# Adding the attention mask in VectorE instead of TensorE in seven of 36 steps

**Profile.** One profiled execution on the slowest core, in us unless ns is written; L12 is line 12 of the kernel. 1 busy time (PEld: TensorE's weight loads), 2 busy tenths in 40 slices (PEclk: granted clock), 3 DMA queues, 4 the chain that ended last, 5 costly groups with the idle time before them and its releaser, 6 DMA issues.

```text
span 1060.8 us, 17543 instructions
## 1 busy us (share of the span) xinstructions
PE 1050.3 (99%) x5821; PEld 876.1 (83%) x5822; DVE 346.0 (33%) x700; ACT 356.3 (34%) x827; POOL 391.3 (37%) x307
## 2 busy tenths in 40 slices
PE   9999999999999999999999999999999999999998
PEld 7999768888888888888888887988888888888886
DVE  6789851112221112211112212433232332333221
ACT  5567452222222222222222222433343344334333
POOL 6223269695836437190634508821010010100000
PEclk9999999999999999999999999999999999999999
DMA  7658545849733324133332402230020002101001
GB/s 210 201 177 277 186 150 199 311 164 316 266 130 105 132 65 170 61 119 119 117 120 79 168 21 97 88 94 20 20 80 21 20 20 61 40 1 40 1 1 40
DMA packets 48994, 119.55 MB, mean 113 GB/s; under 512 B 6128, under 2 KB 11376, under 8 KB 48432
## 3 DMA queue, kind: packets, MB, share of 16 engines
q0 software_dynamic: 16688, 62.66, 17.4%
q1 hardware_dynamic: 18864, 32.36, 9.6%
q10 hardware_dynamic: 13392, 23.86, 6.6%
HBM read 86.61 MB, written 32.24 MB: 112 GB/s over the span
## 4 chain that ended last, share of the span: by engine, by line
PE 96%; ACT 2%; DVE 1%; DMA 1%; issue 0%; POOL 0%; ACTq 0%; SPq 0%; DVEq 0%; POOLq 0%
PE bank L1555 7%; PE bank L1557 7%; PE bank L1574 7%; PE bank L1572 7%; PE bank L1556 7%; PE bank L1573 7%; PE bank L1623 6%; PE bank L1625 6%; PE bank L1624 6%; PE bank L1616 6%; PE bank L1618 6%; PE bank L1617 6%; PE bank L1580 3%; PE bank L1323 3%; PE bank L1349 2%; PE bank L1539 2%
## 5 line engine op out<-in xcount | busy, mean ns | idle before, releaser
L506 POOL TENSOR_TENSOR Wl<-stage,Wh 128x2048 fp32r<-128x2048 f32 x36 | 165.8, 4605 | 3.0
L1196 DVE COPY y_out<-bank 128x512 f32<-128x512 f32 x41 | 28.3, 691 | 346.6 <-PE bank L1574 346.6
L1238 DVE SCALAR_TENSOR_TENSOR bank<-bank,square 128x512 f32<-128x512 f32 x72 | 50.3, 699 | 254.9 <-ACT square L872 254.9
L1555 PE MATMUL bank<-Wh,xT_h 128*128 x328 | 132.4, 404 | 0.9 <-issue 0.9
L1557 PE MATMUL bank<-Wh,xT_l 128*128 x328 | 128.4, 391 | 0.0
L1574 PE MATMUL bank<-Wh,hT_l 128*128 x328 | 128.0, 390 | 0.0
L1572 PE MATMUL bank<-Wh,hT_h 128*128 x328 | 127.8, 390 | 0.1
L1573 PE MATMUL bank<-Wl,hT_h 128*128 x328 | 127.7, 389 | 0.0
L1556 PE MATMUL bank<-Wl,xT_h 128*128 x328 | 127.7, 389 | 0.0
L840 ACT ACTIVATE hT_h<-bank 128x512 fp32r<-128x512 f32 x82 | 44.7, 596 | 246.1 <-PE bank L1580 246.1
L504 POOL CAST Wh<-stage 128x2048 fp32r<-128x2048 f32 x36 | 68.5, 1904 | 145.3 <-PE bank L1574 139.8
(11 more groups left out here) (236 smaller groups left out, 1739.6 us busy)
## 6 DMA issues: line engine op xcount, KB each, us to landing
stage<-w POOLq DMA_DIRECT2D x30, 1024.0 KB, 5.7
y_sorted<-y_out ACTq DMA_DIRECT2D x41, 256.0 KB, 2.1
x_in<-x_sorted ACTq DMA_DIRECT2D x37, 256.0 KB, 2.7
x_sorted<-gath_b SPq DMA_DIRECT2D x20, 256.0 KB, 4.3
v_ring<-vW SPq DMA_DIRECT2D x36, 128.0 KB, 4.0
x_rows<-x_blk SPq DMA_DIRECT2D x36, 128.0 KB, 3.1
x_sorted<-gath_a SPq DMA_DIRECT2D x17, 256.0 KB, 4.2
k_ring<-kT SPq DMA_DIRECT2D x8, 512.0 KB, 5.0
```

The lines of the kernel that those rows point to most:

```text
L506: nc.gpsimd.tensor_tensor(Wl[:, s, cols], stage[:, c % 2], Wh[:, s, cols], ALU.subtract).then_inc(w_ready, 1)
L1555: nc.tensor.matmul(H_ps[a][:], xT_h[:, u, k], high, start=(k == 0), stop=False)
```

**Old kernel.**

| quantity | value |
|---|---|
| median of three runs | 1062.96 us (1062.82 to 1063.3) |
| the profiled execution: its own time, its span | 1062.45 us, 1060.8 us |
| PE busy in the span | 1050.3 us (99%) |
| DVE, ACT, POOL busy in the span | 346.0, 356.3, 391.3 us |
| from 30 to 60 us, ten by ten: PE busy | 10.00, 10.00, 10.00 us |
| the same: DVE busy | 8.04, 7.67, 7.34 us |
| the same: ACT busy | 6.80, 5.68, 5.30 us |
| chain that ended last, by engine | PE 96%, ACT 2%, DVE 1%, DMA 1% |
| granted TensorE clock, mean of the span | 0.999 |

**Computes.**

```python
def _attn_ref(q, k, v):                        # batch 4, heads 8, seq 576, head_dim 64
    scores = scale * np.matmul(q, k.transpose(0, 1, 3, 2))
    rel = pos[:, None] - pos[None, :]
    mask = (rel >= 0) & (rel < 64)
    scores = np.where(mask, scores, -1000000000.0)
    scores = scores - np.max(scores, axis=-1, keepdims=True)
    attn = np.exp(scores)
    attn = attn / (np.sum(attn, axis=-1, keepdims=True) + 1e-09)
    return np.matmul(attn, v)
...
x = _moe_ref(attention, ...)                   # 2304 tokens, 512 wide, 8 experts of 1024, top 2
return _moe2_ref(x, w_in, w_out)               # 512 -> 2048 -> 512
```

**Change tried.** In the even steps 6 to 18, TensorE's mask product is left out and the first product of each score block starts its group. VectorE adds the mask to the finished scores in PSUM, signals itself through a semaphore and then takes the maxima. The copy of the transposed probabilities in these steps moves from VectorE to ScalarE, as it is already in steps 20 to 34.

```diff
-BY_SCALAR = (20, 22, 24, 26, 28, 30, 32, 34)
+MASKED_BY_DVE = (6, 8, 10, 12, 14, 16, 18)
+BY_SCALAR = (6, 8, 10, 12, 14, 16, 18, 20, 22, 24, 26, 28, 30, 32, 34)
...
+        def mask_of(s):
+            i = s // B
+            return mask_first if i == 0 else mask_odd if i % 2 else mask_even
...
                     dve.wait_ge(scored, s + 1)
+                    if s in MASKED_BY_DVE:
+                        scores = S_ps[s % CH][:].rearrange("p (j n) -> p j n", j=J)
+                        dve.wait_ge(const_ready, ODD_CONSTANTS if s // B % 2 else EVEN_CONSTANTS)
+                        nc.vector.tensor_tensor(scores, scores, mask_of(s)[:].unsqueeze(1).to_broadcast([P, J, P]),
+                                                ALU.add).then_inc(masked, 1)
+                        dve.wait_ge(masked, 1 + MASKED_BY_DVE.index(s))
                     nc.vector.tensor_reduce(negmax[:, s % 4], S_ps[s % CH][:].rearrange("p (j n) -> p j n", j=J),
                                             AX_X, ALU.max, negate=True).then_inc(max_found, 1)
...
-                mask = mask_first if i == 0 else mask_odd if i % 2 else mask_even
-                nc.tensor.matmul(S_ps[s % CH][:].rearrange("p (j n) -> p j n", j=J), ident_b[:],
-                                 mask[:].unsqueeze(1).to_broadcast([P, J, P]), start=True, stop=True)
+                added = s not in MASKED_BY_DVE
+                if added:
+                    nc.tensor.matmul(S_ps[s % CH][:].rearrange("p (j n) -> p j n", j=J), ident_b[:],
+                                     mask_of(s)[:].unsqueeze(1).to_broadcast([P, J, P]), start=True, stop=True)
...
                         mm = nc.tensor.matmul(S_ps[s % CH][:, P * j:P * j + P], heads,
-                                              k_ring[:, even:odd + 1:odd - even, b, Q * j:Q * j + Q], start=False,
-                                              stop=True, skip_group_check=True)
+                                              k_ring[:, even:odd + 1:odd - even, b, Q * j:Q * j + Q],
+                                              start=not added, stop=True, skip_group_check=added)
```

More of the change, by code:

```diff
@@ L319, in build @@
         v_loaded = [sem(f"v_loaded{b}") for b in range(B)]
+        masked = sem("masked")
         scored, max_found, bias_ready = sem("scored"), sem("max_found"), sem("bias_ready")
```

**After the run.** The edit hardly moved the run time (-0.15%).

| kernel | median | runs | ratio to before, 95% interval |
|---|---|---|---|
| before | 1063.57 us (1062.17 to 1064.79) | 14 | |
| changed | 1062.08 us (1060.51 to 1063.95) | 14 | 0.9985 [0.9978, 0.9992] |

The medians are 1.49 us apart; by the interval of the ratio the gain lies between 0.85 and 2.3 us. The runs of one kernel spread over more than that, so the place of the gain has to be read from the traces. The changed kernel's profiled execution took 1061.49 us with a span of 1059.9 us; before it was 1062.45 and 1060.8 us.

A forecast was written before the change was run, and what follows sets the result against it. TensorE was taken to bound the kernel from 30 to 60 us; seven mask products at 0.21 us sum to 1.5 us saved, the VectorE add and ScalarE copy not reaching TensorE: 1061.5 us, between 1060.8 and 1062.9.

The forecast's parts named there:

- its 1.5 us: On TensorE's path in the attention: seven mask products removed at 0.21 us each save 1.5 us, if nothing else becomes the limit.
- The price of one product: On TensorE: a mask product costs the 0.21 us to the first score product's start, though listed with 0.38 us.
- The first score product's weights: On TensorE: with the mask product gone their load has nothing to hide behind, so a little of 0.21 us may stay.
- The add and its delay: On VectorE: adding the mask to 128 x 512 PSUM elements takes 0.75 us with its semaphore and delays the bias by that.
- over 2 us of slack: Step 14: exponentials end near 46.9 us, and their transposes run only after step 16's scores, which start at 48.56 us.
- the rival in the prediction: Late bias pushes ScalarE's copies behind TensorE's need in seven steps: 5.3 us lost, 1066.7 us; slower by over 0.2% had chance 0.08.
- The copy on ScalarE: In the seven steps: the added copy takes 0.597 us, in time in which ScalarE waits for the bias.
- most of the 1.5 us: Behind the attention: the chain all starts from the attention's end, so most of the 1.5 us should survive.
- a transfer of expert weights: Behind the attention: a transfer with its own pace could swallow part; a shift in meeting could add or take some tenths.

**Why the prediction was right.**

**What made the kernel faster.** The main cause is the issue time of the seven mask products that TensorE no longer makes. Steps 5 to 20 of the attention, which hold all seven, went from 43.55 to 42.06 us, 1.49 us less, and the medians fell by 1.49 us (1063.57 to 1062.08, ratio 0.9985 [0.9978, 0.9992]). That the two agree to 0.01 us is luck, as the interval runs from 0.85 to 2.3 us. With the products put back and all the rest of the change kept, the kernel took 0.9997 [0.9988, 1.0006] of the time before, and steps 5 to 20 took 43.63 us. With only the copies moved to ScalarE, those steps took the same 43.55 us as before.

**The forecast time.** The prediction subtracted its 1.5 us from 1062.96 us, the median of three runs, and gave 1061.5. Over 14 runs the kernel before took 1063.57 us and the changed one 1062.08, so the forecast gain is borne out, and the time is off by the 0.6 us by which the three runs lay lower.

**The price of one product.** The prediction read it from the distance between two starts, 0.21 us, and not from the listed 0.38 us. It measured 0.213 us in the removal and 0.216 us where 14 products were added to the kernel before (46.58 for 43.55 us over steps 5 to 20; the timed runs said 3.1 us, ratio 1.0029 [1.0016, 1.0042]). The Trainium skill, "TensorE: Matmul & The Clock Gate", section "Wait — 56ns, not 53.3ns?", gives 215.7 ns from start to start for a product of 512 columns at 2.4 GHz; this case agrees, at a granted clock of 1.00. The Trainium skill, "Perfetto Trace Analysis", warns at its head that matmul busy time is a bad metric for how close a kernel is to roofline, because matmuls are pipelined. Here busy time is a poor measure of the gain as well: PE's fell by only 0.4 us (1050.3 to 1049.9) while steps 5 to 20 became 1.49 us shorter.

**The first score product's weights.** The prediction allowed that a little of the 0.21 us might stay, as the weight load lost its cover. Nothing of it stayed: seven removals gave 7 x 0.213 us.

**The add and its delay.** It was priced at 0.75 us from an operation of 0.686 us. It measured 0.689 us and, with its signal, 0.73 us to the start of the maxima (42.53 to 43.26). The exponentials began 0.80 us later relative to the scores. The prediction said that over 2 us of slack remain until the transposes need them. In the changed kernel the last exponential of step 14 ended at 45.60 us and its transposes started at 47.97 in the chain, 2.4 us later. With the products put back and the add kept, the pair of steps 14 and 16 took 5.86 us, as before. So the rival in the prediction, 5.3 us lost by late copies, did not come.

**The copy on ScalarE.** It took 0.598 us, for 0.597 predicted, in time that ScalarE had spent waiting for the bias. The prediction did not ask whether the move was needed. Mostly it was not: with the copies back on VectorE the timed gain stood (0.9984 [0.9975, 0.9994]) and the pair of steps 14 and 16 kept the 5.65 us of the changed kernel. The move bought a little reserve: without it TensorE lost 0.16 us once in the trace, between steps 10 and 11. Another 0.36 us was lost there between steps 6 and 7, but before the first copy that was put back; the attention was catching up after late first loads.

**What survived to the end.** The prediction let "most of the 1.5 us" survive and suspected a transfer of expert weights. In the profiled pair 0.40 us came back between step 20 and the expert tiles and 0.39 us in them, with 0.20 us gained before step 5, so that the spans differ by 0.9 us. The first loss began with a values product whose end reached its two readers about 1 us late, at 97.2 us, and which two ScalarE weight casts then passed on. The execution with fourteen added products lost 0.37 us in that stage in the same way; the one with only the copies moved lost nothing there. The cause of the late signal was not found. The DMA engines were busy nearly all the time around it, but so they were in the kernel before, which had no such delay; it was not tested. The loss in the tiles is mostly one tile of 12.71 us for 12.25. Single long tiles stand in the traces of all four other variants, two of which have no add in VectorE, and the kernel before has no such tile and the shortest last stage of the six traces (918.13 us, for 918.52 to 919.09). So this loss probably belongs to the execution and not to the change. The medians cannot tell: their interval holds both 1.49 and 0.9 us.

**What stays open.** The kernel with only the copies moved was 0.11% slower than the one before, [0.02%, 0.20%]. Its trace has the extra time before step 5 and in one expert tile (13.1 us), where its instructions are those of before. Whether that is chance was not settled. If the copies did cost 1 us, the changed kernel should have lost it against the one with the copies put back. It shows no such loss (0.9985 and 0.9984), but each of these intervals is itself over 1 us wide.

**What to carry to other kernels.**

Price a matmul on a saturated TensorE by the distance to the next start (here 0.21 us), not by its listed duration (0.38 us), and look at the slack of what the work is moved to in its own rhythm: here a pair of steps. Here the work that left the saturated engine gave back its full issue time, as the engine that took it had room in the same step, and the add lengthened a latency that nobody waited for. When the expected gain is smaller than the spread of single runs, compare the same stretch in two traces: 15 steps agreed here to 0.1 us where whole runs of one kernel differed by about 3 us. Look also at what came before such a stretch: an attention that began late lost up to 0.36 us in its next steps, ahead of anything that the edit touched.

**What the runs showed of the hardware.**

The spread between executions has a source at the start. TensorE waits there for queries, which GpSimd can spread only after their load has landed (time waited, count, longest). In the changed kernel it was step 4 that waited:

```profile
PE bank L1327 <- POOL q_bd L560: 0.6, 1, 0.6
```

In the changed kernel with TensorE's mask products put back it was step 2, whose queries had landed at 10.02 us:

```profile
PE bank L1327 <- POOL q_bd L560: 2.9, 1, 2.9
```

The longer wait cost more than its own time. After it the granted clock of TensorE was 0.50, which is 1.2 GHz, from 11.5 to 14.5 us. The same score products of step 2 took 1.00 us in the first of these traces and 1.80 us in the second (start, duration):

```profile
9.05 1.00 PE L1333 MATMUL bank<-k_ring,q_bd 128*128 128x64 f32 x8
```

```profile
11.31 1.80 PE L1333 MATMUL bank<-k_ring,q_bd 128*128 128x64 f32 x8
```

The products of step 2 started 2.26 us later, and the scores of step 5 3.23 us later (16.53 and 19.76 us), though nothing ahead of step 6 differs in the computation of the two. The spans of the profiled executions differ accordingly (1059.9 and 1064.9 us), while the timed medians of those two kernels differ by 1.8 us. The trace with the copies put back on VectorE has the same: a wait of 2.4 us, then a clock of 0.50 from 11.5 to 14.0 us. The other four traces kept a clock of 1.00 there.

Both executions with the lower clock have a mean granted clock of 0.998. Of the 28 timed executions of the kernel before, seven have 0.998; their median is 1065.35 us, and that of the other 21 is 1063.85. That is a difference as large as the gain of this change. Whether those seven also waited at the start is not shown, as they have no trace.

The completion of a product can also reach its readers late without TensorE ceasing to issue. In the changed kernel the values product of one late step was issued from 95.46 us, TensorE's next products followed at 96.08 and 96.35 us, and VectorE and ScalarE saw its end only at 97.25 us. It occurred in two of the six traces.
